# Last stage of an attention and two-expert-layer kernel: tokens taken in the order in which expert tiles complete them, first block prepared beside the last tiles

## The chip, the cores and the metric

The kernel runs on one core of a Trainium2 chip, in one launch. The metric is device time in microseconds (us); lower is better. Several executions are timed, and one further execution is profiled.

## The reference

Three parts follow each other, all in float32:

```
attention:  q, k, v of shape (4, 8, 576, 64); k and v averaged over groups of 8 keys
            x = softmax(q k^T / 8) v, reordered to 2304 tokens x 512
first layer (8 experts, 512 -> 1024 -> 512):
            noisy = x w_gate + log1p(exp(x w_noise)) * noise
            per token the two largest of 8; weights = softmax over these two
            out = sum over the two: weight * (relu(x w1[e]) w2[e])
second layer (4 experts, 512 -> 1024 -> 512), every token through every expert:
            p = probs / sum(probs);  out = sum over e: p[e] * (relu(x w1[e]) w2[e])
```

The second layer treats each token by itself, so its tokens may be taken in any order, if each result row goes to its own token.

## The kernel before

A matmul operand is split into a high part (rounded to the engine's reduced float32) and a low part (the rest), and three products of such parts replace one. "Rounding" and "low part" below mean these two steps. All five engines run one program each, and wait for one another by semaphores; the order of work on an engine is the order in which its block of the kernel is written. SP issues loads and stores. POOL issues the indirect transfers (one row of 2 KB for each of 128 partitions), and computes as well.

**Attention and selection** (0 to about 140 us). Token tiles of 128 go through scores, softmax, values and gate logits. DVE picks the two experts (`select`), counts ranks with small matmuls on PE (`ranks`), and gives each (token, expert) pair a row in a list sorted by expert (`places`). POOL scatters the attention rows to `x_sorted` in DRAM (`scatter`, line 453). DVE then makes a table with one code for each tile of 128 sorted rows: the expert, the weight slot, whether the tile is in use, and which weight pieces POOL must split beside it. `y_places` finds where a pair's result row will stand in `y_sorted`.

**Expert tiles** (about 144 to 645 us). There are 44 places for tiles (`TILES_B`), 36 of which are in use whatever the data (`SURE_TILES`); with this data 40 are. They are unrolled by four (`UNROLL_B`): groups 0 to 8 in a loop, groups 9 and 10 written out, with an If around the work of every tile (`guarded`). In `b_step` of tile j, PE transposes the hidden rows of tile j (`h_turn`, line 751), transposes the rows of tile j+2 (`x_turn`, line 723), computes the up products of tile j+1 (`up`, line 742) and the down products of tile j (`down`, line 768). ACT makes high parts and ReLUs (lines 1050, 1032, 1041), issues row loads and stores (lines 1017, 1057); DVE makes low parts and copies y rows out (lines 1479, 1377, 1490). POOL (`tile_b`) splits the next expert's weights in four pieces (rounding at line 544, low part at line 547), once the expert that used the slot is through: it waits for PE's count of finished tiles (`first`). At the first tile of the last expert POOL also makes the operands of the last stage's first two units (`unit_first`).

**Between the stages.** POOL waits for all y stores and fetches, for each of the six row tiles of block 0 (768 tokens in their original order), the two y rows of every token (`fetch`, line 526). ACT scales the first (`scale_first`, line 1107), DVE adds the second times its weight (`combine`, line 1523), PE transposes the sum (`x2_turn`, line 804), and ACT and DVE make from each pair of row tiles the parts and the sums which the products need (`pair_hi`, `sums_hi`, `pair_sums`, `pair_plain`, `pair_lo`; lines 1115 to 1125 and 1534 to 1555).

**Last stage** (about 678 us to the end). A unit is 256 hidden columns of one expert; there are 16. A pass of units 0 to 15 works on block 0 alone, then the 16 units come again for blocks 1 and 2 together. For each unit and block PE computes seven products (`up`, line 818; a two-by-two scheme with seven products, not eight, of 128 x 384 each, 42 matmuls) and six outputs (`down`, line 845, 36 matmuls). PE's order is up(0), up(1), down(0), up(2), down(1), and so on. Each unit's first product is copied by ACT (`h_hi_d`, line 1135), and PE adds another product into that bank only after this copy; DVE forms the block sums (`hidden`, lines 1570 to 1584), ACT and DVE make the ReLU's parts (lines 1137 to 1143, 1559), and DVE adds each output, times the domain weight, to the result (`accumulate`, line 1602).

The weights of a unit come by SP into `raw`, in two slots. For units from 2 on POOL makes four weight sums (`w1_sums`, lines 469 to 474), ACT rounds (`w1_high`, lines 1151 to 1153; `w2_high`, line 1158), POOL makes the low parts (`w1_low`, line 487; `w2_low`, line 491). `w1_high(n)` waits for `wsum_ok`, the weight sums of unit n. ACT's program of this stage, which sets the order:

```
for s in range(SOLO):
    h_hi_d(s, s % 2)
    ...
    w1_high(s + 2, s % 2, 6 * s + 6)
    if s:
        w2_high((s + 1) % 2, (s + 1) // 2 + 1, BT * s)
```

POOL's, for unit 2: the fetches of row tiles 6 to 8, then `w1_sums(2)`, then `w1_lows(2)`. SP stores block 0's results after step 15 and those of blocks 1 and 2 at the end (`store`, line 314).

## Time and profile before

| | us |
|---|---|
| median of three runs | 1442.73 (1440.98 to 1444.19) |
| profiled execution: time | 1448.34 |
| profiled execution: span, first to last instruction | 1446.6 |
| PE busy in the span | 1352.0 (93%) |
| DVE busy | 703.8 (49%) |
| POOL busy | 642.5 (44%) |
| ACT busy | 396.1 (27%) |
| mean granted TensorE clock | 0.974 of full |

Times below are us from the start of the span. A row of the timeline gives an instruction's start, its duration, its engine, its line in the kernel and what it writes and reads; in square brackets stands how long the engine had been idle, and what ended that. PEld is PE's weight load, SPq and ACTq are transfers that these engines issued. The windows view gives each engine's busy time in a stretch, with the granted clock of TensorE as a share of full speed.

### The profile page before, as it was taken

How to read it: one execution, taken by the hardware profiler on the slowest of the kernel's cores; microseconds unless marked ns; L12 is line 12 of the kernel's file. 1: busy time of each engine (PE TensorE's matmuls, PEld its weight loads, DVE VectorE, ACT ScalarE, POOL GpSimd, SP SyncE). 2: the span in 40 equal slices, each digit the busy share in tenths (PEclk: the TensorE clock that was granted, in tenths of full speed). 3: DMA queues.
4: the chain of work that ended last, by engine and by line, in shares of the span. 5: the costliest groups of instructions: out<-in, count | busy, mean ns of one | idle time of the engine just before them, and what ended most of it. 6: DMA issues, size and time to landing. Idle time of an engine off the chain costs nothing.

```text
span 1446.6 us, 22234 instructions
## 1 busy us (share of the span) xinstructions
PE 1352.0 (93%) x6969; PEld 1188.2 (82%) x6970; DVE 703.8 (49%) x1296; ACT 396.1 (27%) x743; POOL 642.5 (44%) x421
## 2 busy tenths in 40 slices
PE   5882899999999999974999999999999999999999
PEld 5882788888888888863889889888998998998987
DVE  4775422222222222214676785766556556556565
ACT  2451222222222222213443343422223222223211
POOL 2235448265382744705677686632223432223300
PEclk9996999999999999995999999999999999999999
DMA  9937233242332423124222222220000110000002
GB/s 268 286 115 288 75 130 127 70 159 82 121 130 72 159 72 130 60 73 131 73 74 100 91 101 73 73 88 30 30 29 29 39 48 29 29 29 29 15 0 87
DMA packets 64110, 131.91 MB, mean 91 GB/s; under 512 B 4984, under 2 KB 22520, under 8 KB 63992
## 3 DMA queue, kind: packets, MB, share of 16 engines
q1 hardware_dynamic: 45432, 86.79, 17.9%
q0 software_dynamic: 6528, 22.42, 4.9%
q10 hardware_dynamic: 12096, 22.03, 4.6%
q8 instruction: 29, 0.48, 0.1%
q14 instruction: 25, 0.20, 0.0%
HBM read 106.57 MB, written 28.84 MB: 94 GB/s over the span
## 4 chain that ended last, share of the span: by engine, by line
PE 51%; DVE 2%; issue 1%; DMA 0%; ACT 0%; POOL 0%; DVEq 0%; POOLq 0%
PE banks L845 26%; PE banks L818 24%; PE banks L804 1%; DVE acc L1602 0%; DVE x_ops L1555 0%; DVE acc L1523 0%; DMA acc<-y_sorted,y_pos_int 0%; POOL acc L526 0%; DVE hD L1559 0%; DVE x_ops L1552 0%; DVE x_sums L1536 0%; DVE x_ops L1544 0%; DVE x_ops L1546 0%; ACT x_ops L1118 0%; DVE x_sums L1538 0%
## 5 line engine op out<-in xcount | busy, mean ns | idle before, releaser
L845 PE MATMUL banks<-unit_w,hD 128*128 128x512 f32 x1728 | 403.6, 391 | 0.8 <-DVE acc L1602 0.8
L845 PEld LDWEIGHTS banks<-unit_w,hD 128*128 128x128 f32 x1728 | 322.6, 188 | 69.1 <-DVE acc L1602 4.1
L818 PE MATMUL banks<-x_ops,unit_w_ops 128*128 128x384 f32 x2016 | 363.2, 337 | 10.0 <-issue 4.6
L818 PEld LDWEIGHTS banks<-x_ops,unit_w_ops 128*128 128x128 f32 x2016 | 355.2, 190 | 15.9 <-issue 9.0
L1602 DVE SCALAR_TENSOR_TENSOR acc<-banks,prob_norm,acc 128x512 f32<-128x512 f32 x270 | 200.5, 748 | 107.9 <-PE banks L845 107.4
L742 PE MATMUL banks<-expert_w,xT 128*128 (+1 forms) x960 | 231.4, 397 | 1.6 <-DVE xT L1377 1.6
L487 POOL TENSOR_TENSOR unit_w_ops<-raw_weights,unit_w_ops 128x512 fp32r<-128x512 f32 x64 | 67.7, 1080 | 363.5 <-ACT unit_w_ops L1153 363.4
L768 PE MATMUL banks<-expert_w,hT 128*128 (+1 forms) x960 | 224.4, 389 | 2.8 <-issue 2.8
L768 PEld LDWEIGHTS banks<-expert_w,hT 128*128 128x128 f32 x960 | 180.2, 188 | 40.3 <-issue 3.0
L742 PEld LDWEIGHTS banks<-expert_w,xT 128*128 128x128 f32 x960 | 178.6, 189 | 38.9 <-issue 2.1
L1490 DVE COPY y_rows<-banks 128x512 f32<-128x512 f32 x40 | 27.7, 692 | 335.2 <-PE banks L768 335.2
L544 POOL TENSOR_TENSOR expert_w<-raw_weights,zeros 128x2048 f32 x28 | 100.9, 3603 | 188.9 <-PE banks L768 171.0
L547 POOL TENSOR_TENSOR expert_w<-raw_weights,expert_w 128x2048 f32 x28 | 129.1, 4612 | 5.2 <-POOL expert_w L544 5.2
L1559 DVE SCALAR_TENSOR_TENSOR hD<-block_sums,hD 128x384 fp32r<-128x384 f32 x144 | 87.3, 633 | 28.6 <-ACT hD L1137 28.4
L1050 ACT CAST hT<-banks 128x512 fp32r<-128x512 f32 x80 | 43.0, 590 | 205.3 <-PE banks L751 205.3
L1041 ACT ACTIVATE h_rows<-banks 128x512 f32<-128x512 f32 x80 | 43.5, 596 | 178.4 <-PE banks L742 178.4
L491 POOL TENSOR_TENSOR unit_w<-raw_weights,unit_w 128x1024 fp32r<-128x1024 f32 x32 | 77.2, 2413 | 29.7 <-ACT unit_w L1158 29.4
L1135 ACT COPY block_sums<-banks 128x384 f32<-128x384 f32 x48 | 23.1, 481 | 208.5 <-PE banks L818 203.3
L487 POOL TENSOR_TENSOR unit_w_ops<-weight_sums,unit_w_ops 128x1024 fp32r<-128x1024 f32 x32 | 78.8, 2462 | 0.0
L1479 DVE TENSOR_TENSOR hT<-banks,hT 128x512 fp32r<-128x512 f32 x80 | 51.5, 686 | 50.0 <-ACT hT L1050 50.0
L1137 ACT ACTIVATE hD<-block_sums 128x384 fp32r<-128x384 f32 x48 | 25.3, 526 | 159.9 <-DVE block_sums L1576 156.7
L453 POOL DMA_INDIRECT x_sorted<-x_sb,pos_int x36 | 40.7, 1130 | 44.5 <-DVE pos_int L1338 34.8
(179 smaller groups left out, 1162.1 us busy)
## 6 DMA issues: line engine op xcount, KB each, us to landing
raw_weights<-in_w SPq DMA_DIRECT2D x32, 1024.0 KB
raw_weights<-in_w1b SPq DMA_DIRECT2D x32, 512.0 KB, 3.4
raw_weights<-in_w2b SPq DMA_DIRECT2D x32, 512.0 KB, 3.3
x_rows<-x_sorted ACTq DMA_DIRECT2D x44, 256.0 KB, 2.7
y_sorted<-y_rows ACTq DMA_DIRECT2D x40, 256.0 KB, 2.0
out<-acc SPq DMA_DIRECT2D x18, 256.0 KB, 2.0
qT<-in_q SPq DMA_DIRECT2D x3, 1152.0 KB, 16.3
kv_half<-in_k SPq DMA_DIRECT2D x5, 576.0 KB, 11.5
```

The lines of the kernel that those rows point to most:

```text
L487: ins = pool.tensor_tensor(lo, src, hi.bitcast(F32), ALU.subtract)
L491: pool.tensor_tensor(w2o[:, par, 1, :], raw[:, par, 1024:2048], w2o[:, par, 0, :].bitcast(F32), ALU.subtract).then_inc(w2_ok, 1)
L544: pool.tensor_tensor(hi, src, zeros[:, 0:1].to_broadcast([P, 2048]), ALU.add).then_inc(split_no, 1)
L547: pool.tensor_tensor(lo, src, hi.bitcast(F32), ALU.subtract).then_inc(raw_used[r % 2], 1)
L742: mm = pe.matmul(bank[n][:, :], xT[:, u % 2, st, c, :], wall[:, bass.ds(slot, 1), 0, mv, FF * c + 512 * n:FF * c + 512 * n + 512], start=( ...
L768: mm = pe.matmul(bank[5 + u % 2][:, :], hT[:, u % 2, st, c, :], wall[:, bass.ds(slot, 1), 1, mv, D * c:D * c + D], start=(t == 0), stop=(t ...
L818: mm = pe.matmul(dst[:, 0:HALF], w1o[:, par, st, b, c, :], x2o[:, blk, a, mv, c, :], start=(first and t == 0), stop=(t == 5), skip_group_c ...
L845: mm = pe.matmul(bank[5 + t % 3][:, :], hD[:, buf, st, c, P * t:P * t + P], w2o[:, par, mv, D * c:D * c + D], start=(n == 0), stop=(n == 3 ...
L1041: r = act.activation(h_sb[:, 512 * n:512 * n + 512], bank[n][:, :], ACT.Relu)
L1479: d = dve.tensor_tensor(hT[:, u % 2, 1, 4 * n:4 * n + 4, :], bank[2 + n][:, :].rearrange("p (c r) -> p c r", c=4), hT[:, u % 2, 0, 4 * n:4 ...
L1559: dve.scalar_tensor_tensor(out=hD[:, buf, 1, m, at:at + HALF], in0=src, scalar=0.0, in1=hD[:, buf, 0, m, at:at + HALF].bitcast(F32), op0=A ...
L1602: dve.scalar_tensor_tensor(out=to, in0=bank[5 + t % 3][:, :], scalar=p, in1=to, op0=ALU.mult, op1=ALU.add).then_inc(acc_ok, 1)
```

## The change

1. `TILES_B` becomes 43; the groups of unused tiles are written out tile by tile. A skipped store waits for one store less.
2. A token's class is the larger of its two experts. DVE marks the classes, PE counts ranks in class order with 19 small matmuls, DVE turns them into each token's place (`order_i`) ahead of the first tile's low part.
3. A record of nine words for every token (two y positions, two weights, four domain weights, the token's number) is scattered by POOL into DRAM in this order: 18 indirect transfers, six after the first weight piece of tile 0, twelve after tile 3. One load brings them back sorted (`recs`).
4. The last loop group (tiles 32 to 35) is written separately. POOL fetches rows of row tiles 0 to 3 after tile 33's place, 4 and 5 after tile 34's; only tiles 0 to 31 are read for them (`DONE_TILES`). ACT scales and DVE combines them in tiles 33 to 35; PE transposes them (`first_turn`) in tiles 34 and 35, in bank 7; ACT copies the transposed rows to SBUF (`first_copy`).
5. After the last tile's place POOL makes unit 0's up operands, the first block's operands from the copied rows (`first_block`), unit 1's up operands, and the low part of unit 0's down weights, which ACT now rounds after its part of unit 0. The fetches for row tiles 6 to 8 follow.
6. PE goes from the last tile straight into `up(0, 0, 0)`.
7. The results are stored by POOL, scattered by token number. Buffers of the last stage are laid out anew.

The diff, cut to its core:

```diff
-TILES_B = -(-(2 * N // P + EXPERTS - 1) // UNROLL_B) * UNROLL_B
+TILES_B = 2 * N // P + EXPERTS - 1
...
+DONE_TILES = 4 * UNROLL_B * 2
...
+REC = 2 + 2 + EXP2 + 1
...
 def tile_of(n):
     b, i = divmod(n, BT)
-    return BT * b + i // 2 + (0 if i % 2 else 3)
+    return BT * b + (i // 2 + (0 if i % 2 else 3) if b else i)
 def y_row(n, k):
-    place = PLACES[n][k]
-    return acc[:, place // BT, place % BT, :]
+    if n >= BT:
+        return acc[0][:, PLACES[n % BT][k], :]
+    return early[:, n % 4, :] if k else acc[1][:, n, :]
...
+    def rounded(hi, src):
...
+        return pool.tensor_tensor(hi, src, z.to_broadcast(shape), ALU.add)
...
     def unit_first(n):
         pool.wait_ge(w1_in[n], 16)
...
+        w = raw[:, n, 0:1024].rearrange("p (c m f) -> p c m f", c=KD, m=2)
...
+        t1, t2, t3, t4 = (w1f[n][:, t] for t in (T1, T2, T3, T4))
+        pool.tensor_tensor(t3, b22, b12, ALU.subtract)
+        after(pool.tensor_tensor(t1, b12, b11, ALU.subtract))
+        after(pool.tensor_tensor(t2, b22, t1, ALU.subtract))
+        after(pool.tensor_tensor(t4, t2, b21, ALU.subtract))
+        plain, b22_parts, sums = w1_parts(n)
...
+        rounded(plain[0], plain[2])
+        rounded(b22_parts[0], b22_parts[2])
+        after(rounded(sums[0], sums[2]))
+        for hi, lo, src in (plain, b22_parts, sums):
+            ins = pool.tensor_tensor(lo, src, hi.bitcast(F32), ALU.subtract)
+        ins.then_inc(w1_ok, 1)
+    def first_block():
...
+        pool.wait_ge(x2T_ok, 3)
+        rounded(op(A11, 0), quarter(0, 0))
+        after(rounded(op(A12, 0), quarter(0, 1)))
+        pool.tensor_tensor(op(A11, 1), quarter(0, 0), op(A11, 0).bitcast(F32), ALU.subtract)
+        pool.tensor_tensor(op(A12, 1), quarter(0, 1), op(A12, 0).bitcast(F32), ALU.subtract)
+        pool.wait_ge(x2T_ok, BT)
+        after(rounded(op(A22, 0), quarter(1, 1)))
+        pool.tensor_tensor(op(A22, 1), quarter(1, 1), op(A22, 0).bitcast(F32), ALU.subtract)
+        pool.tensor_tensor(total(S3), quarter(0, 0), quarter(1, 0), ALU.subtract)
+        after(pool.tensor_tensor(total(S1), quarter(1, 0), quarter(1, 1), ALU.add))
+        after(pool.tensor_tensor(total(S2), total(S1), quarter(0, 0), ALU.subtract))
+        after(pool.tensor_tensor(total(S4), quarter(0, 1), total(S2), ALU.subtract))
...
+        after(rounded(hi, totals))
+        pool.tensor_tensor(lo, totals, hi.bitcast(F32), ALU.subtract).then_inc(first_x2, 1)
...
-        pool.wait_ge(w2_hi, n - 1)
+        pool.wait_ge(w2_hi, n + 1)
         w2_low(par)
     def fetch(n):
         for kk in range(2):
-            pool.indirect_dma_start(y_row(n, kk), None, y_sorted[:, :],
-                                    bass.IndirectOffsetOnAxis(ap=posy_i[:, tile_of(n), kk:kk + 1], axis=0)
+            pool.indirect_dma_start(y_row(n, kk), None, y_sorted[:, :] if n >= BT else y_sorted[0:DONE_TILES * P, :],
+                                    bass.IndirectOffsetOnAxis(ap=posy_s[:, tile_of(n), kk:kk + 1], axis=0)
                                     ).then_inc(yp_in[n % 6], 16)
+    def sort_records(first, end):
+        for t in range(first, end):
+            pool.indirect_dma_start(records[:, :], bass.IndirectOffsetOnAxis(ap=order_i[:, t:t + 1], axis=0),
+                                    rec[:, t, :], None).then_inc(rec_out, 16)
+    def store(b, step):
+        for t in range(BT):
+            pool.wait_ge(acc_ok, BT * step + t + 1)
+            pool.indirect_dma_start(out[:, :], bass.IndirectOffsetOnAxis(ap=token_s[:, BT * b + t, :], axis=0),
+                                    acc[(b + 1) % 2][:, t, :], None).then_inc(stored, 16)
...
+    tile_b(0, 0)
+    pool.wait_ge(order_ok, 1)
+    pool.wait_ge(wts_ok, len(GROUPS))
+    pool.wait_ge(p_ok, 1)
+    sort_records(0, 6)
+    for u in range(1, UNROLL_B):
         tile_b(0, u)
-    with pool.Fori(1, GROUPS_B) as g:
+    sort_records(6, NT)
+    pool.wait_ge(rec_out, 16 * NT)
+    pool.dma_start(recs[:, :, :].rearrange("p (b t) r -> p b (t r)", b=3),
+                   records.rearrange("(b p t) r -> p b (t r)", b=3, p=P)).then_inc(recs_in, 16)
+    with pool.Fori(1, SURE_GROUPS - 1) as g:
         for u in range(UNROLL_B):
             tile_b(g, u)
+    with pool.Fori(SURE_GROUPS - 1, SURE_GROUPS) as g:
+        tile_b(g, 0)
+        tile_b(g, 1)
+        pool.wait_ge(recs_in, 16)
+        for i in range(2):
+            pool.wait_ge(y_out[i], 16 * DONE_TILES // 2)
+        for n in range(4):
+            fetch(n)
+        tile_b(g, 2)
+        for n in range(4, BT):
+            pool.wait_ge(x2T_ps, n - 3)
+            fetch(n)
+        tile_b(g, 3)
+    for j in range(SURE_TILES, TILES_B):
+        tile_b(*divmod(j, UNROLL_B))
+    unit_first(0)
+    first_block()
+    unit_first(1)
+    w2_of(0, 0)
+    pool.wait_ge(y_ps, TILES_B)
     for i in range(2):
-        pool.wait_ge(y_out[i], 16 * TILES_B // 2)
-    for n in range(BT):
-        fetch(n)
+        pool.wait_ge(y_out[i], 16 * ((TILES_B + 1 - i) // 2))
     for n in range(2, SOLO + 2):
...
-        if n > 2:
-            w2_of(n - 1, (n - 1) % 2)
+        w2_of(n - 1, (n - 1) % 2)
...
+    store(0, SOLO - 1)
...
+    store(1, STEPS - 2)
+    store(2, STEPS - 1)
+    pool.wait_ge(stored, 16 * NT)
...
+    pe.wait_ge(class_ok, 1)
+    pe.matmul(order_cols, upper[:, :], class_b[:, :, :], start=True, stop=False, skip_group_check=True)
+    for j in range(1, NT + 1):
+        mm = pe.matmul(order_cols[:, EXPERTS * j:], ones_b[:, :], class_b[:, 0:NT + 1 - j, :],
+                       start=False, stop=j == NT, skip_group_check=True)
+    mm.then_inc(order_ps, 1)
...
+    def first_turn(n):
+        pe.wait_ge(x2_ok, n + 1)
+        if n:
+            pe.wait_ge(x2T_ok, n)
+        else:
+            pe.wait_ge(order_ok, 1)
+        for c in range(KD):
+            mm = pe.transpose(bank[7][:, P * c:P * c + P], y_row(n, 1)[:, P * c:P * c + P], ident[:, :])
+        mm.then_inc(x2T_ps, 1)
...
+        if len(turns) > 0:
+            first_turn(turns[0])
...
+    with pe.Fori(SURE_GROUPS - 1, SURE_GROUPS) as g:
+        codes[0] = load_code(pe, UNROLL_B * g)
+        b_step(g, 0)
+        b_step(g, 1)
+        b_step(g, 2, sure=True, turns=(0, 1, 2))
+        b_step(g, 3, sure=True, turns=(3, 4, 5))
...
+    pe.wait_ge(w1_ok, 1)
+    pe.wait_ge(first_x2, 1)
+    up(0, 0, 0)
     pe.wait_ge(y_ok, TILES_B)
-    for n in range(BT):
-        x2_turn(n)
...
+    def scale_first(n):
+        act.wait_ge(yp_in[n % 6], 32 * (n // 6 + 1))
+        act.activation(y_row(n, 0), y_row(n, 0), ACT.Copy, scale=wts_s[:, tile_of(n), 0:1]).then_inc(half_ok, 1)
+    def first_copy(n):
+        act.wait_ge(x2T_ps, n + 1)
+        act.copy(acc[1][:, n, :], bank[7][:, :]).then_inc(x2T_ok, 1)
...
+    act.wait_ge(recs_in, 16)
+    with act.Fori(SURE_GROUPS - 1, SURE_GROUPS) as g:
+        b_step(g, 0)
+        b_step(g, 1, rows=((), (), ((scale_first, 0), (scale_first, 1))))
+        b_step(g, 2, sure=True, rows=((), ((first_copy, 0), (scale_first, 2), (scale_first, 3)), ((first_copy, 1),)))
+        b_step(g, 3, sure=True, rows=(((first_copy, 2),), ((first_copy, 3), (scale_first, 4), (scale_first, 5)),
+                           ((first_copy, 4),)))
+    act.wait_ge(y_filled, 16)
     for t in range(2):
         codes[t] = load_code(act, SURE_TILES + t)
...
         h_hi_d(s, s % 2)
+        if s == 0:
+            w2_high(0, 1, 0)
+            for u in range(UNROLL_B):
+                act.wait_ge(xg_in[u], 16 * len(range(u, TILES_B, UNROLL_B)))
         if s in turned:
             pair_hi(turned[s])
             sums_hi(turned[s])
         for n in scaled.get(s, ()):
             scale_first(n)
         w1_high(s + 2, s % 2, 6 * s + 6)
-        if s:
-            w2_high((s + 1) % 2, (s + 1) // 2 + 1, BT * s)
+        w2_high((s + 1) % 2, (s + 1) // 2 + 1, BT * s)
     pair_hi(7)
...
+    dve.tensor_scalar(class_b[:, NT, :], eidx[:, :], 0.0, None, ALU.mult)
+    then(dve.tensor_tensor(cmax[:, :, :], idx[:, :, 0:1], idx[:, :, 1:2], ALU.max))
+    dve.tensor_tensor(class_b[:, 0:NT, :],
+                      eidx[:, :].rearrange("p (s e) -> p s e", s=1).to_broadcast([P, NT, EXPERTS]),
+                      cmax[:, :, :].to_broadcast([P, NT, EXPERTS]), ALU.is_equal).then_inc(class_ok, 1)
...
+    dve.wait_ge(order_ps, 1)
...
+    dve.tensor_copy(order_i[:, :], order_f[:, :]).then_inc(order_ok, 1)
...
+    dve.wait_ge(recs_in, 16)
+    with dve.Fori(SURE_GROUPS - 1, SURE_GROUPS) as g:
+        b_step(g, 0)
+        for u in range(1, UNROLL_B):
+            b_step(g, u, sure=True, rows=(2 * u - 2, 2 * u - 1))
```

## Rows read from the trace of the kernel before

**Rows 1.** Windows: stretch, length, busy us (instructions) per engine, PE clock, DMA share, GB/s.
```profile
649.00:677.00 28.00, 6.66 (x24) 4.29 (x24) 13.35 (x27) 10.45 (x21) 13.39 (x14) 0.50 0.40 114
677.00:684.00 7.00, 6.20 (x22) 6.23 (x23) 1.90 (x4) 0.96 (x2) 5.76 (x7) 0.58 0.66 191
...
700.00:1400.00 700.00, 694.56 (x3499) 625.88 (x3498) 445.31 (x723) 211.71 (x380) 305.26 (x247) 1.00 0.15 51
```

**Rows 2.** Timeline, last tile to first unit: start, us, engine, line, work, [idle before].
```profile
639.53 5.73 PE L768 MATMUL banks<-expert_w,hT 128*128 x24 [2.75 <-issue]
...
651.58 0.99 POOL L526 DMA_INDIRECT acc<-y_sorted,y_pos_int  x1 [34.12 <-ACTq L1084]
...
652.87 0.96 POOL L526 DMA_INDIRECT acc<-y_sorted,y_pos_int  x1 [0.30 <-issue]
...
656.36 0.72 ACT L1107 ACTIVATE acc<-acc,pair_weights 128x512 f32<-128x512 f32 x1 [18.47 <-DMA acc<-y_sorted,y_pos_int]
...
677.80 8.82 PE L818 MATMUL banks<-x_ops,unit_w_ops 128*128 128x384 f32 x36 [2.89 <-issue]
```

**Rows 3.** Timeline, first unit's end and second unit's start.
```profile
687.26 1.33 PE L818 MATMUL banks<-x_ops,unit_w_ops 128*128 128x384 f32 x6 [0.65 <-DVE block_sums L1576]
...
689.78 0.52 ACT L1143 ACTIVATE hD<-block_sums 128x384 fp32r<-128x384 f32 x1
...
690.21 0.60 ACT L1151 CAST unit_w_ops<-raw_weights 128x512 fp32r<-128x512 f32 x1
...
692.15 0.48 ACT L1135 COPY block_sums<-banks 128x384 f32<-128x384 f32 x1
```

**Rows 4.** Timeline of PE: two transposition groups in a tile.
```profile
563.14 0.60 PE L723 MATMUL banks<-ident,x_rows 128*128 128x128 f32 x4
563.49 5.74 PE L742 MATMUL banks<-expert_w,xT 128*128 x24
```

**Rows 5.** Timeline of POOL: last weight piece, first unit's preparation.
```profile
554.91 4.62 POOL L547 TENSOR_TENSOR expert_w<-raw_weights,expert_w 128x2048 f32 x1 [0.19 <-POOL expert_w L544]
...
587.00 0.73 POOL L469 TENSOR_TENSOR weight_sums<-raw_weights 128x256 f32<-128x256 f32 x1 [27.47 <-PE banks L768]
...
597.86 1.90 POOL L507 TENSOR_TENSOR unit_w<-raw_weights,zeros 128x1024 fp32r<-128x1024 f32 x1
```

**Rows 6.** Lines, 600 to 720 us: ACT rounds one unit's down weights.
```profile
L1158 ACT CAST unit_w<-raw_weights 128x1024 fp32r<-128x1024 f32 x1 | 1.1, 1050 | 3.7 <-PE banks L845 3.7
```

**Rows 7.** Timeline of PE: first unit's down outputs, third unit's up products.
```profile
698.69 8.36 PE L845 MATMUL banks<-unit_w,hD 128*128 128x512 f32 x36
706.89 7.48 PE L818 MATMUL banks<-x_ops,unit_w_ops 128*128 128x384 f32 x42
```

**Rows 8.** Timeline of DVE, before and beside the first tile.
```profile
145.45 0.69 DVE L1377 TENSOR_TENSOR xT<-banks,xT 128x512 fp32r<-128x512 f32 x1 [9.51 <-ACT xT L1032]
...
151.55 0.46 DVE L1357 TENSOR_TENSOR logits<-one_hots,cnt 128x288 f32<-128x288 f32 x1
```

**Rows 9.** Timeline of POOL, start of the expert tiles.
```profile
154.20 3.60 POOL L544 TENSOR_TENSOR expert_w<-raw_weights,zeros 128x2048 f32 x1 [17.95 <-issue]
...
170.95 3.60 POOL L544 TENSOR_TENSOR expert_w<-raw_weights,zeros 128x2048 f32 x1 [8.37 <-PE banks L768]
...
219.89 3.60 POOL L544 TENSOR_TENSOR expert_w<-raw_weights,zeros 128x2048 f32 x1 [23.82 <-PE banks L768]
...
281.13 3.60 POOL L544 TENSOR_TENSOR expert_w<-raw_weights,zeros 128x2048 f32 x1 [27.76 <-PE banks L768]
```

**Rows 10.** Source line 453, the attention rows' scatter: durations, landing.
```profile
L453 POOL DMA_INDIRECT x_sorted<-x_sb,pos_int x36: 967/972/3037, 63.2 to 135.1; - x36
...
DMA to landing us min/median/max: 5.4/5.7/5.9
```

**Rows 11.** Timeline, last stores and last accumulation.
```profile
1429.55 15.01 SPq L314 DMA_DIRECT2D out<-acc  x12
...
1443.45 0.75 DVE L1602 SCALAR_TENSOR_TENSOR acc<-banks,prob_norm,acc 128x512 f32<-128x512 f32 x1 [0.61 <-PE banks L845]
```

333 lines of the change are left out of this document (165 added, 168 removed).

## Prediction, made before the changed kernel was run

> **What bounds the kernel now.** I read the windows first. From 700 us on TensorE is busy 694.6 of 700 us at full clock, so there only fewer matmuls would help; at 649 to 684 it is busy 12.9 of 35 us and the granted clock is 0.50, then 0.58 [rows 1]. That hole, between the expert tiles and the last stage, is what a reordering can win. The timeline of the hole comes next: the last real tile's down matmuls end at 645.26; the first fetch is issued at 651.58, when the last stores have landed and four unused tiles are passed; the first scaled row is at 656.36; the first unit's products start at 677.80 [rows 2]. In between, each pair of row tiles goes DMA, ACT, DVE, PE, ACT, DVE. The first unit's last product ends at 688.59 and the third unit's products start at 706.89 [rows 3, 7]. From 706.89 on both kernels issue the same matmuls, so **the change is worth what it takes off 706.89**, less what it costs at the end. I number the second stage's units 0, 1, 2.
>
> **Removed.** Out of the hole go the wait for the last store, six pairs of fetches, six scalings and combinations, the transpositions and the three pair steps: all of 645.26 to 677.80, 32.5 us. They can go because block 0's 768 tokens now have both experts among the tiles below 32.
>
> **Added to the tiles.** Six transposition groups of four. A group of four adds 0.35 us between starts, and is itself 0.60 long [rows 4]: 2.1 to 3.6 us, I take 0.4 each (it lies in a dense stream), **2.4 us**. Their inputs are in time: POOL's last weight piece ends at 559.5 [rows 5], tile 31 ends at 281.1 + 22 x 12.25 = 550.6 [rows 9] and is stored by then, eight fetches at 1.29 us [rows 2] end at 569.9, and the first transposition is due beside tile 34, at some 576. ACT's scalings (0.72 each [rows 2]) stand behind the ReLU of the next tile, with 5.6 us of down matmuls over them; DVE's combinations stand ahead of the y copy, in idle time. Without this cover each would cost its own 0.7 us per row tile.
>
> **PE from the last tile to unit 0.** PE has to pass three unused tiles, with no store and no landing in its way. The rows give 0 as the least and 6.3 (645.26 to 651.58, everything together) as the most; PE's own gaps in such code are 2.75 and 2.89 [rows 2], so I take **2.7**. Unit 0's products would start at 645.3 + 2.4 + 2.7 = 650.4, if POOL has made the operands. POOL: unit 0's up operands took 597.86 - 587.00 = 10.9 us [rows 5], and may start at 587.8 plus seven empty tile heads (0 to 5 us, I take 4): done at 603. The first block: 5,376 elements a partition (three plain quarters of 768, four sums of 768) rounded at 3.60 / 2048 [rows 9], as many subtracted at 4.62 / 2048 [rows 5], 3,072 summed at the dearer 0.73 / 256 [rows 5]: 9.5 + 12.1 + 8.8 = 30 us, done at 633. Unit 1's operands: 644. Both are early, by 17 us and by about 14. After a gap of only 2.7 us I leave the clock at full (tile 39 followed a gap of 2.75 and took the usual time for 24 matmuls), so unit 0 takes 7.5 as unit 2 does [rows 7]: 650.4 to **657.9**.
>
> **The new wait.** Here most of the gain is given back. Unit 0's down weights and the fetches of rows 6 to 8 used to be done beside the tiles and beside unit 0. Now POOL's order is: low part of unit 0's down weights (it waits for ACT's rounding, which stands behind all of unit 0's ReLUs), six fetches, unit 2's weight sums. And ACT's order is: round unit 0's down weights, **wait for unit 2's weight sums**, round them, round unit 1's down weights, and only then copy unit 1's first product (h_hi_d, line 1135), without which PE can't add the second product into that bank. Behind ACT's wait stand DVE's sums for unit 1 and PE from unit 1's fifth product on. In us from 657.9: ReLUs 1.7 (688.59 to 690.30 [rows 3]), ACT rounding 1.05 [rows 6], POOL low part 2.3 (half of 4.62 [rows 5]), six fetches 5 x 1.29 + 0.99 = 7.4 [rows 2], four sums at 0.73 = 2.9 [rows 5], ACT rounding 1.9 (690.21 to 692.15 [rows 3]), 1.05, the copy 0.48: 18.8, so **676.7**. Unit 1's rest: 18 of 42 matmuls at 7.48 / 42 are 3.2 us; the most is 6.5 (692.15 to 698.69 [rows 3, 7]). I take 3.2, and for the clock 2.4 more: PE stands still for over 10 us first, and coming out of the old hole 36 matmuls took 8.82 [rows 2] where 36 at full clock take 6.4 [rows 7]. Unit 0's down outputs take 8.2 [rows 7]. Unit 2 starts at 676.7 + 3.2 + 2.4 + 8.2 = 690.5 against 706.89: **16.4 us earlier**. Its own operands (POOL's low parts, about 4.5 us after ACT's) are there by 680.
>
> **The start.** DVE gets about ten small instructions; the like of them, with 288 elements, took 0.46 [rows 8], so at most 5 us, in 9.51 us of idle [rows 8] in which PE, too, has nothing to do for its 19 small matmuls: nothing, on the path. POOL scatters 18 records of 128 x 36 bytes. The row scatter repeats after 1.29 at best, and took 3.04 at most [rows 2, 10]. Six lie in the 8.37 us ahead of 170.95; twelve and a landing (15.5 + 5.9 [rows 10]) after the end of three more pieces (170.95 + 3 x 8.37 = 196.1) reach 217.5, ahead of 219.89 [rows 9]: nothing. One load of 256 KB less to y_sorted's tail is also nothing I can place.
>
> **The stores.** SP's 18 become POOL's, by token number. The last twelve follow one accumulation each, 15.01 / 11 = 1.36 apart [rows 11], POOL needs 1.29: it keeps up. After the last accumulation (1444.20) the span has 2.4 us. A fetch needs 3.5 from its issue to its user [rows 2], an attention scatter landed after 5.7 [rows 10], in loaded queues. So 1.1 to 4.3 us more; I take **1.5**, as the queues are idle there. The Trainium skill, "DMA: Bandwidth & Descriptors", Specifications, puts the first byte at about 1 us from GpSimd and 0.6 from the other queues; by that alone the end would be 0.4 longer and the sum 1.1 better. Block 0's six stores in mid-stage have a whole down and up ahead of DVE's wait for them: nothing.
>
> **Sum.** 16.4 - 1.5 = 14.9. The profiled execution took 1448.34 (span 1446.6), 5.6 over the median of three, 1442.73; I take the difference over unchanged: **1427.8**.
>
> **Rivals.** (1) *The chain through ACT doesn't hold PE*: ACT or POOL have done those steps before unit 0 ends. Then unit 1 follows in about a microsecond and unit 2 starts at some 675: 30 us in all, 1412. The order of the code speaks against it. (2) *POOL is late*: the block's operands have row pitches that these rows don't have. From 1.4 times my 41 us on PE waits; at 1.6 times it is 7 us, 1435. For: it is the slowest engine per element here; against: 17 us of slack. (3) *The records are slow.* All 18 at 3.04: the pieces shift by 9.7, and POOL is free at 248.1 instead of 219.89. The third expert's four pieces take 33.5 and are due at 281.1 - 11.4 = 269.7, so 16.3 of these 28.2 us are hidden and 11.9 are not: 1440. Against: only one of 36 rows was that long. The Trainium skill, "DMA: Bandwidth & Descriptors", Specifications, says that below 512 bytes a DMA reads, modifies and writes; a record's row has 36. No scatter of such rows is in this trace. (4) *Slower: the stores bound the end.* At c us between POOL's stores, the first at 1413.2, the end is 1413.2 + 11c + 5.7; it passes 1446.6 from c = 2.5 on, and at 3.04 it is 5.8 over: 1448.5. For: one scatter took it; against: that was in full queues, while here a mean of 1.3 is all that is needed. (5) *It isn't done as said*: the transpositions stall the tiles by as much as they save, and the time stays.
>
> **How the numbers follow.** Forecast 0.76; (1) 0.08; (2) 0.06; (3) 0.04; (4) 0.04; (5) 0.02. Unknown terms: PE's gap -2.7 to +3.6, unit 1's rest -2.4 to +3.3, the end -0.4 to +2.8, fetches in a burst +2, the median itself 1.7. Together about 8 to either side, which takes in (2) and leaves out (1), (3) and (4): 1419 to 1436. No change that can be told is within 0.2% (2.9 us). Faster: the forecast, (1), (2), and half of (3): 0.92; same: 0.04; slower: 0.04.
>
> **What would show it.** Right: TensorE starts unit 0 near 650; fetches of rows 6 to 8 around 663 to 670, and in this time a gap of some 12 us inside unit 1, ended through ACT's copy of line 1135; a granted clock that falls there and is back some 5 us later; unit 2 near 690. Wrong: no gap in unit 1 (rival 1); PE waiting for the first block's operands (2); the third expert's up matmuls waiting for POOL (3); stores over 2.5 us apart (4); or a second gap after 690, which would mean that POOL doesn't catch up.

## The result: faster by 0.3%, some 13 us above the forecast time

Over 20 runs the changed kernel has a median of 1440.88 us (1434.69 to 1444.73), the kernel before, over 20 runs beside it, 1445.1 (1439.7 to 1450.5). The ratio is 0.9966 (95%: 0.9955 to 0.9977), some 4.9 us. That is faster by more than 0.2%, as forecast, but the forecast was 1427.8 and its range ended at 1436: the time lies above it. The gain is a third of the 14.9 us that were forecast. The profiled execution took 1441.72 (span 1439.3, mean granted clock 0.976), where before took 1448.34 (1446.6, 0.974).

I split both spans at two events, the first weight piece on POOL and the end of the last accumulation on DVE (the last instruction of both kernels that computes):

| stretch, us | before | after | difference | forecast |
|---|---|---|---|---|
| start of span to first weight piece on POOL | 154.20 | 148.78 | -5.4 | 0 |
| first weight piece to end of last accumulation | 1290.0 | 1277.8 | -12.2 | -16.4 |
| last accumulation to end of span | 2.4 | 12.7 | +10.3 | +1.5 |
| span | 1446.6 | 1439.3 | -7.3 | -14.9 |

The middle line is the change at work, and it gave three quarters of its forecast. It repeats: in five profiles that differ at most in the last stores the stretch takes 1277.8 to 1280.3 us, in the two with the old order 1290.0 and 1293.2. The last line took most of it back. The first is worth less than it looks: in ten profiles of kernels with the new order that first piece starts anywhere from 144.8 to 151.5 (mean 147.5), in the two of kernels with the old order at 154.2 and 149.4.

The windows of the kernel after, in the stretch where before had its hole [rows 1] (columns as there):

```profile
640.00:650.00 10.00, 6.56 (x25) 5.61 (x25) 0.69 (x1) 0.48 (x1) 8.24 (x7) 0.84 0.11 38
650.00:660.00 10.00, 8.74 (x50) 8.45 (x50) 4.74 (x9) 2.94 (x5) 1.41 (x1) 0.99 0.13 45
660.00:670.00 10.00, 1.68 (x10) 1.36 (x8) 0.00 (x0) 0.00 (x0) 8.31 (x10) 0.69 0.64 201
670.00:680.00 10.00, 5.29 (x17) 5.29 (x18) 3.08 (x6) 4.21 (x7) 7.78 (x6) 0.50 0.09 27
680.00:690.00 10.00, 10.00 (x46) 8.60 (x46) 8.06 (x13) 5.00 (x8) 7.93 (x8) 0.96 0.26 88
710.00:1400.00 690.00, 684.98 (x3452) 617.82 (x3451) 437.64 (x708) 201.78 (x363) 294.62 (x240) 1.00 0.15 49
```

TensorE now works up to 660, then does 1.68 of 10 us and 5.29 of the next 10, the latter at a granted clock of 0.50. The hole of 649 to 684 [rows 1] has become one of 661 to 675. From 710 on TensorE has nothing to win, as before.

The timeline shows what ends this new hole (start, us, engine, line, work, idle before and its releaser):

```profile
643.66 0.69 DVE L1649 COPY y_rows<-banks 128x512 f32<-128x512 f32 x1 [7.68 <-PE banks L886]
647.06 0.98 PE L958 MATMUL banks<-x_ops,unit_w_hi 128*128 128x384 f32 x2 [3.44 <-PEq L285]
...
657.48 1.03 ACT L1306 CAST unit_w<-raw_weights 128x1024 fp32r<-128x1024 f32 x1
658.59 2.43 POOL L523 TENSOR_TENSOR unit_w<-raw_weights,unit_w 128x1024 fp32r<-128x1024 f32 x1 [10.19 <-ACT unit_w L1306]
661.16 0.96 POOL L595 DMA_INDIRECT acc<-y_sorted,sorted_record  x1
...
667.43 0.95 POOL L595 DMA_INDIRECT acc<-y_sorted,sorted_record  x1 [0.30 <-issue]
...
670.55 0.72 POOL L506 TENSOR_TENSOR weight_sums<-weight_sums,raw_weights 128x256 f32<-128x256 f32 x1
671.47 0.62 ACT L1298 CAST unit_w_hi<-raw_weights 128x512 fp32r<-128x512 f32 x1 [12.96 <-POOL weight_sums L506]
...
673.24 1.04 ACT L1306 CAST unit_w<-raw_weights 128x1024 fp32r<-128x1024 f32 x1
...
674.19 0.47 ACT L1282 COPY block_sums<-banks 128x384 f32<-128x384 f32 x1
...
674.71 1.01 PE L958 MATMUL banks<-x_ops,unit_w_hi 128*128 128x384 f32 x2 [13.03 <-ACT block_sums L1282]
```

Read it from the bottom. TensorE waited 13.03 us for ACT's copy of unit 1's first product. ACT had stood 12.96 us until POOL's last weight sum for unit 2. POOL had done, one after another, unit 0's low part (for which it had waited 10.19 us until ACT's rounding), six fetches of rows for block 1 and four sums. None of POOL's work in that chain is work for unit 1. This is the wait that the prediction named: from the last product of unit 0 (656.01) to the end of the copy (674.66) are 18.65 us, forecast 18.8.

The end of the kernel, timeline and window (compare [rows 11]):

```profile
1425.70 0.97 POOL L607 DMA_INDIRECT out<-acc,sorted_record  x1 [0.45 <-DVE acc L1769]
1425.85 0.75 DVE L1769 SCALAR_TENSOR_TENSOR acc<-banks,sorted_record,acc 128x512 f32<-128x512 f32 x1 [0.61 <-PE banks L985]
1427.06 0.97 POOL L607 DMA_INDIRECT out<-acc,sorted_record  x1 [0.39 <-issue]
```

```profile
1426.00:1439.00 13.00, 0.00 (x0) 0.00 (x0) 0.60 (x1) 0.00 (x0) 1.65 (x2) 0.59 0.14 55
```

The last accumulation ends at 1426.60 and the last store is issued by 1428.03. Then 11.3 us pass in which no engine computes and nothing is issued. In the 13 us of the window TensorE is not busy at all.

Two suspects of the prediction are cleared by the source view of the two new scatters, that of the records (line 601) and that of the output rows (line 607):

```profile
L601 POOL DMA_INDIRECT token_records<-token_record,token_order x18: 964/970/985, 157.4 to 205.1; - x18
...
DMA to landing us min/median/max: 2.1/2.9/5.3
```

```profile
L607 POOL DMA_INDIRECT out<-acc,sorted_record x18: 967/974/1169, 929.7 to 1427.1; - x18
...
DMA to landing us min/median/max: 2.7/2.7/2.9
```

No record took over 0.985 us on POOL, and they landed after 2.9 in the middle. The output stores landed after 2.7 to 2.9. So of the 11.3 us at the end at most 2.9 are the data's way; some 8.4 are something else. The trace names it, though no view shows it: from 1429.96 on, when the last landing has been waited for, POOL executes the DRAIN that closes its program. It lasts 9.14 us, and 0.24 us after its end the span ends. DVE's program closes with a DRAIN too, and that is over 0.05 us after the last accumulation.

### The profile page after: what moved, and what is told of

It reads as the page before. It is cut to its first block, busy times and chain, and to the rows that moved or that the text cites. A ratio compares the mean times of both kernels' runs of the same rounds, so it can differ in the third digit from the quotient of the medians.

```text
span 1439.3 us, 22170 instructions
## 1 busy us (share of the span) xinstructions
PE 1350.9 (94%) x6988; PEld 1190.7 (83%) x6989; DVE 698.7 (49%) x1282; ACT 394.2 (27%) x736; POOL 703.6 (49%) x469
## 4 chain that ended last, share of the span: by engine, by line
PE 83%; DVE 5%; POOL 5%; issue 3%; DMA 1%; ACT 1%; POOLq 1%; SPq 0%; ACTq 0%; DVEq 0%
PE banks L985 26%; PE banks L958 23%; PE banks L860 13%; PE banks L886 13%; PE banks L869 2%; PE banks L760 1%; PE banks L841 1%; DMA kv_half<-in_v 1%; PE banks L738 1%; POOL x_sorted L486 1%; POOL x_ops L530 1%; POOL unit_w_lo L549 1%; PE banks L748 1%; DVE acc L1769 1%; POOL unit_w_hi L530 0%
## 5 line engine op out<-in xcount | busy, mean ns | idle before, releaser
L958 PE MATMUL banks<-x_ops,unit_w_hi 128*128 128x384 f32 x1344 | 345.5, 338 | 22.6 <-ACT block_sums L1282 13.0
L958 PEld LDWEIGHTS banks<-x_ops,unit_w_hi 128*128 128x128 f32 x1344 | 245.9, 190 | 28.4 <-ACT block_sums L1282 13.3
L1769 DVE SCALAR_TENSOR_TENSOR acc<-banks,sorted_record,acc 128x512 f32<-128x512 f32 x270 | 200.5, 747 | 105.6 <-PE banks L985 105.5
L519 POOL TENSOR_TENSOR unit_w_lo<-raw_weights,unit_w_hi 128x512 fp32r<-128x512 f32 (+1 forms) x60 | 64.1, 1091 | 340.4 <-ACT unit_w_hi L1300 340.4
L958 PE MATMUL banks<-x_ops,unit_w_lo 128*128 128x384 f32 x672 | 226.7, 337 | 0.0
L958 PEld LDWEIGHTS banks<-x_ops,unit_w_lo 128*128 128x128 f32 x672 | 127.4, 190 | 0.0
L1726 DVE SCALAR_TENSOR_TENSOR hD<-block_sums,hD 128x384 fp32r<-128x384 f32 x144 | 92.4, 669 | 28.6 <-ACT hD L1284 28.4
L519 POOL TENSOR_TENSOR unit_w_lo<-weight_sums,unit_w_hi 128x1024 fp32r<-128x1024 f32 x30 | 74.0, 2467 | 0.0
```

The costliest lines, as they stand in the source:

```text
L519: ins = pool.tensor_tensor(lo, src, hi.bitcast(F32), ALU.subtract)
L958: mm = pe.matmul(dst[:, 0:HALF], (w1h, w1l)[st][par][:, b, c, :], x2o[blk][:, a, mv, c, :], start=(first and t == 0), stop=(t == 5), skip_ ...
L1726: dve.scalar_tensor_tensor(out=hD[:, buf, 1, m, at:at + HALF], in0=src, scalar=0.0, in1=hD[:, buf, 0, m, at:at + HALF].bitcast(F32), op0=A ...
L1769: dve.scalar_tensor_tensor(out=to, in0=bank[5 + t % 3][:, :], scalar=p, in1=to, op0=ALU.mult, op1=ALU.add).then_inc(acc_ok, 1)
```

## Experiments

### The stores away from POOL: the last twelve, then the last six

Theory A holds that it is POOL, through the stores that it issues, that makes the end late. In the first kernel SP issues the last twelve stores, in the second POOL issues block 1's six and SP block 2's six. Both kernels write the rows concerned in plain token slots of a spare buffer, so those output rows are left out.

```diff
 # SP, after its last weight load
+for b, step in ((1, STEPS - 2), (2, STEPS - 1)):   # second kernel: ((2, STEPS - 1),)
+    for t in range(BT):
+        sp.wait_ge(acc_ok, BT * step + t + 1)
+        sp.dma_start(out_v[:, BT * b + t, :], acc[(b + 1) % 2][:, t, :]).then_inc(S("sp_stored"), 16)
+sp.wait_ge(S("sp_stored"), 16 * 12)                # second kernel: 16 * 6
+sp.wait_ge(stored, 16 * (NT - 12))                 # second kernel: NT - 6
 # POOL
-store(1, STEPS - 2)                                # second kernel: stays
-store(2, STEPS - 1)
-pool.wait_ge(stored, 16 * NT)
```

> The changed kernel, but the last twelve stores (blocks 1 and 2) are plain stores issued by SP, in the blocks' own row order, into a spare DRAM buffer and not to each token's row of the result; block 0 is still scattered by POOL. Theory A (what is lost at the end belongs to POOL's having issued the last transfers): the stretch from the last accumulation (1426.6 in the changed kernel) to the end of the span, 12.7 us there, is back at the 2.4 us of the kernel before, so the time is 10.3 us below the changed kernel's, about 0.990 of the kernel before. Theory B (the end of the span has another cause, the closing of any engine or the new last stage itself): the stretch stays near 12.7 and the ratio near 0.997.

> The changed kernel, but only the last six stores (block 2) are plain stores by SP, into the spare buffer; block 1's six are scattered by POOL, whose last issue is then near 1420, some 8 us before SP's last. Theory A1 (POOL needs a fixed time, about 11 us from its last issue to its end, whatever else goes on): the end comes at about 1420 + 1 + 11 = 1432, 5 us after the last accumulation and not 12.7. Theory A2 (it begins only when the program of all engines is through): 12.7 as in the changed kernel. Theory B: 12.7 as well.

Measured: with twelve on SP 1430.51 (1429.16 to 1434.78), ratio to before 0.9906 (0.9878 to 0.9934); with six on each queue 1433.13 (1430.21 to 1437.8), 0.9914 (0.9887 to 0.9942). The end of the two timelines, twelve first:

```profile
1410.37 15.00 SPq L436 DMA_DIRECT2D spare_out<-acc  x12
...
1424.27 0.75 DVE L1774 SCALAR_TENSOR_TENSOR acc<-banks,sorted_record,acc 128x512 f32<-128x512 f32 x1 [0.61 <-PE banks L990]
```

```profile
1421.00 7.12 SPq L436 DMA_DIRECT2D spare_out<-acc  x6
...
1427.03 0.75 DVE L1775 SCALAR_TENSOR_TENSOR acc<-banks,sorted_record,acc 128x512 f32<-128x512 f32 x1 [0.61 <-PE banks L991]
```

The spans end at 1427.5 and 1431.0, so 2.5 and 3.2 us after the last accumulation, where it was 12.7. So it is POOL that made the end late. The second kernel says more. Its POOL has issued its last store by 1421.16, and in the trace its closing DRAIN is over at 1430.02, 8.9 us later; that was expected at about 11. SP's later stores, out by 1428.12, were waited for until 1430.77, so here SP ends the span and not POOL. What POOL does after its last store runs beside the others, and is paid only if POOL stops last.

### The wait for the last store moved from POOL to SP

POOL still issues all eighteen stores, and only the wait for their landing moves.

```diff
 # SP, at its end
+sp.wait_ge(stored, 16 * NT)
 # POOL
 store(2, STEPS - 1)
-pool.wait_ge(stored, 16 * NT)
```

> The changed kernel, all stores scattered by POOL as there; only the last wait, for the landing of all eighteen, is moved from POOL to SP, so that POOL's program ends with its last issue. If the 12.7 us tail is landing (2.7) and then a closing of POOL that starts after its wait, the tail falls to the larger of the two, about 10; if the closing itself contains the landing or the wait isn't what starts it, it stays at 12.7.

Measured: 1439.73 (1433.81 to 1442.61), ratio 0.9954 (0.9936 to 0.9973).

```profile
1426.28 0.75 DVE L1769 SCALAR_TENSOR_TENSOR acc<-banks,sorted_record,acc 128x512 f32<-128x512 f32 x1 [0.61 <-PE banks L985]
1427.49 0.97 POOL L608 DMA_INDIRECT out<-acc,sorted_record  x1 [0.39 <-issue]
```

The span is 1437.9: 9.4 us after the end of that issue instead of 11.3, and 10.9 after the last accumulation, where about 10 was expected. The wait for the landing was 1.9 of it; the rest is POOL's closing DRAIN, which ends at 1437.61 in this trace. This is read from one profile each: the ratio, 0.9954, can't be told from the changed kernel's 0.9966.

### One plain store on POOL in the kernel before

The reverse: nothing of the change, but the very last of the eighteen stores is issued by POOL, as an ordinary store and not a scatter (the edit in short).

```diff
 # SP
-store(2, STEPS - 1)
+for t in range(BT - 1): ...    # five of block 2's six, as before
 # POOL, at its end
+pool.wait_ge(acc_ok, BT * STEPS)
+pool.dma_start(out_rows_of_the_last_tile, acc[:, 1, BT - 1, :]).then_inc(S("pool_stored"), 16)
+pool.wait_ge(S("pool_stored"), 16)
```

> The kernel before, with one edit: the very last of its eighteen stores is issued by POOL (a plain store, no index table), which waits for it; all others stay with SP. Theory A, sharpened by the first runs (POOL closes 8 to 9 us after the wait behind its last transfer, whatever kind that is): last accumulation to end of span goes from 2.4 us to between 11 and 13, so the ratio to the kernel before is about 1.006. Rival (the tail needs the scatter by index): it stays near 3.5, ratio 1.000 to 1.001. Beside it: where does the first POOL weight piece start? 154.2 in the one profile of the kernel before, 144.8 to 148.8 in five profiles of the changed kernel and its variants. If the change made that difference, it is near 154 here; if it is chance, it may lie anywhere from 145 to 154.

Measured: 1453.88 (1450.52 to 1456.64), ratio 1.0048 (1.0016 to 1.008).

```profile
1441.86 0.75 DVE L1608 SCALAR_TENSOR_TENSOR acc<-banks,prob_norm,acc 128x512 f32<-128x512 f32 x1 [0.61 <-PE banks L851]
1442.90 0.59 POOL L616 DMA_DIRECT2D out<-acc  x1 [44.40 <-DVE acc L1608]
```

The span is 1452.2: 9.6 us after the last accumulation where before has 2.4, and 8.7 after the end of the issue. One store of the eighteen costs the kernel before 7.2 us in the profile, 6.9 by the ratio. So neither a scatter nor many stores are needed for a late end. But 9.6 lies below the 11 to 13 that were expected, as the closing DRAIN is shorter here. The traces have it for every kernel; six of them:

| kernel | POOL's last work | its end (of a wait: start of DRAIN), us | end of DRAIN, us | between, us | end of span |
|---|---|---|---|---|---|
| before | low part of weights | 1400.09 | 1406.57 | 6.5 | 1446.64 |
| before, one store on POOL | wait for a plain store | 1445.42 | 1451.95 | 6.5 | 1452.19 |
| changed, twelve stores on SP | low part of weights | 1380.91 | 1389.42 | 8.5 | 1427.47 |
| changed, six stores on SP | scatter | 1421.15 | 1430.02 | 8.9 | 1431.00 |
| changed, wait on SP | scatter | 1428.46 | 1437.61 | 9.1 | 1437.85 |
| changed | wait for the scatters | 1429.96 | 1439.10 | 9.1 | 1439.34 |

The first and the third row decide what the runs alone left open. There POOL's last work is a computation, and its last DMA lies far back, yet the DRAIN takes 6.5 and 8.5 us all the same. So what is paid is not the price of a DMA at the end: it is POOL's closing, which follows its last work or wait of any kind, and which came to stand at the end of the span when the stores were moved. No run was made in which POOL ends last on a computation. Why the closing takes 6.5 us in the kernel before and 8.5 to 9.1 in the others is open.

### The six fetches and unit 2's sums ahead of unit 0's down weights

Now the other part, the 13.03 us in unit 1. POOL is idle for 10.19 us ahead of unit 0's low part; here it does the fetches and the sums in that time.

```diff
 unit_first(1)
-w2_of(0, 0)
 pool.wait_ge(y_ps, TILES_B)
 ...                             # the landing of the last y tiles, as before
+pool.wait_ge(x2T_ps, BT)
+for r in range(BT, BT + 3):
+    fetch(r)
+w1_sums(2, 0, 2)
+w2_of(0, 0)
 ...                             # and both are left out where they stood, in the loop at n == 2
```

> The changed kernel with POOL's order altered behind unit 1's operands: the six fetches of row tiles 6 to 8 and unit 2's weight sums come ahead of the low part of unit 0's down weights, in the 10.2 us in which POOL waited there. Theory of the new wait (ACT's wait for unit 2's sums holds PE inside unit 1 for 13.0 us, and the clock falls in it): the gap is gone, unit 2 starts near 674 instead of 688.7, and the time is 13 to 15 us below the changed kernel's, about 0.987 of the kernel before. Rival (PE would have stood still there anyway, for DVE or the first rows): the gap moves and less than 4 us are won.

Measured: 1427.44 (1425.57 to 1430.11), ratio 0.9875 (0.9848 to 0.9902). Timeline of PE, then the windows:

```profile
663.70 0.62 PE L957 MATMUL banks<-x_ops,unit_w_hi 128*128 128x384 f32 x2 [0.49 <-ACT block_sums L1281]
```

```profile
660.00:670.00 10.00, 9.51 (x51) 8.64 (x50) 6.10 (x10) 5.52 (x11) 10.00 (x7) 1.00 0.27 85
670.00:680.00 10.00, 9.99 (x50) 8.72 (x49) 7.82 (x12) 4.21 (x7) 7.93 (x7) 1.00 0.24 74
```

The gap in unit 1 is 0.49 us, and the granted clock stays at 1.00 where it had been 0.69 and 0.50. From tile 39's end to the end of unit 0's down outputs it takes 30.6 us instead of 45.4. The tail is unchanged, 12.7, and from the last issue to the end of the span again 11.3. So the two causes, POOL's order in unit 1 and POOL's closing at the end, are independent.

### The sums ahead of the fetches

A smaller edit in the same place: POOL's order after unit 0's low part becomes sums, fetches. ACT's wait should end six fetches earlier.

```diff
 if n == 2:
     pool.wait_ge(x2T_ps, BT)
+    w1_sums(2, 0, 2)
     for r in range(BT, BT + 3):
         fetch(r)
-w1_sums(n, n % 2, n // 2 + 1)
+else:
+    w1_sums(n, n % 2, n // 2 + 1)
```

> The changed kernel with one swap on POOL: unit 2's weight sums come ahead of the six fetches of row tiles 6 to 8, everything else as it is. By the chain as predicted (the fetches are 7.2 us of the 13.0 us in which PE stands still inside unit 1), the gap falls to about 5.8 us, and the clock probably keeps its level; 7 to 10 us below the changed kernel, ratio about 0.991. If another wait ends last there, the gap falls by less.

Measured: 1443.02 (1438.36 to 1445.94), ratio 0.9983 (0.9964 to 1.0002), where some 0.991 was expected: no gain over the changed kernel. The gap shrank as expected, from 13.03 to 5.64 us; but tile 39 to the end of unit 0's down outputs takes 44.2 us, and another profile of the unedited changed kernel has 44.2 as well. The timeline of PE, a window, and the timelines of DVE and POOL show where the gain went:

```profile
665.96 1.01 PE L960 MATMUL banks<-x_ops,unit_w_hi 128*128 128x384 f32 x2 [5.64 <-ACT block_sums L1284]
...
680.82 5.49 PE L987 MATMUL banks<-unit_w,hD 128*128 128x512 f32 x12 [4.25 <-DVE acc L1774]
```

```profile
680.80:686.30 5.50, 5.48 (x13) 4.34 (x14) 4.04 (x5) 0.80 (x1) 4.63 (x3) 0.50 0.01 3
```

```profile
673.18 5.92 DVE L1728 SCALAR_TENSOR_TENSOR hD<-block_sums,hD 128x384 fp32r<-128x384 f32 x1
...
673.18 6.92 DVE L1728 SCALAR_TENSOR_TENSOR hD<-block_sums,hD 128x384 fp32r<-128x384 f32 x2
680.03 0.74 DVE L1774 TENSOR_SCALAR acc<-banks,sorted_record 128x512 f32<-128x512 f32 x1
```

```profile
671.86 2.40 POOL L519 TENSOR_TENSOR unit_w_lo<-weight_sums,unit_w_hi 128x1024 fp32r<-128x1024 f32 x1
674.23 2.42 POOL L523 TENSOR_TENSOR unit_w<-raw_weights,unit_w 128x1024 fp32r<-128x1024 f32 x1
...
677.98 0.71 POOL L504 TENSOR_TENSOR weight_sums<-raw_weights,weight_sums 128x256 f32<-128x256 f32 x1
678.77 0.92 POOL L506 TENSOR_TENSOR weight_sums<-weight_sums,raw_weights 128x256 f32<-128x256 f32 x1
```

The third fence has one row twice, alone and merged with the next. Two DVE instructions that usually take 0.55 us each took 6.92 together, the first of them 5.92 (the longest at this line; the median is 0.55). They read two SBUF tensors; the 48 instructions of the same line that read a PSUM bank and one SBUF tensor never took more than 0.56. POOL ran eight instructions in a row from 669.90 to 679.69, with one gap, of 0.08 us, at 678.69. DVE's long instruction ended at 679.11, 0.42 us after that gap began. TensorE waited 4.25 us for a bank that DVE had to free, and came out of this wait at a granted clock of 0.50: its next 12 matmuls took 5.49 us, where the 24 ahead of the wait had taken 5.64. The wait and this half speed, some 2.7 us, used up nearly all of the 7.4 us by which the gap in unit 1 had shrunk. My expectation had no term for either.

### The same, with a pause for POOL

Theory P says that POOL's unbroken run holds DVE. Here POOL waits, ahead of the low part of unit 1's down weights, until DVE has made all eight low parts of the hidden rows, four of unit 0 and four of unit 1. It is the kernel above with two more lines:

```diff
+if n == 2:
+    pool.wait_ge(hD_lo, 8)
 w2_of(n - 1, (n - 1) % 2)
```

> The kernel of the run e7_sums_first with one wait more: POOL holds the low part of unit 1's down weights until DVE has made unit 1's four low parts. Theory P (in e7 a DVE instruction with two SBUF inputs, line 1728, could not start while POOL ran its instructions without a pause; it took 5.9 us for 0.55, and PE stood still for 4.25 us behind it): the pause lets DVE through, its longest there is at most 2.4 us above 0.55, PE's gap of 4.25 us is gone, and the time is some 4 us or more below e7's. Rival (the gap in e7 had another cause): PE's gap stays, or moves to POOL's later low part, and the time is e7's or above it.

> The kernel of e7_sums_first once more, on the same chip as f1_sums_first_pool_pause and the changed kernel. Its ten runs lay in two groups, near 1438.5 and near 1445. If the DVE wait depends on how the instructions happen to fall, two groups again, and the long DVE instruction here or a longer one; if the groups were chance of the chip, one.

> The changed kernel, unaltered, beside the two above: ratio 0.9966 again within its interval. Its profile also tells what of the first one was chance: whether the first weight piece on POOL starts again near 148.8 (154.2 and 149.4 in the two profiles of kernels with the old last stage), and whether the last real tile's down matmuls again run at the lower clock (7.3 us for 24, against 5.7).

Measured, all three beside the same runs of before: with the pause 1434.3 (1433.12 to 1439.88), ratio 0.9926 (0.9898 to 0.9954); the swap alone, again, 1442.53 and 0.9964 (0.9942 to 0.9987); the changed kernel, again, 1443.13 and 0.9976 (0.9955 to 0.9996). With the pause, PE, DVE and POOL:

```profile
676.50 1.65 PE L989 MATMUL banks<-unit_w,hD 128*128 128x512 f32 x6 [1.24 <-DVE acc L1776]
```

```profile
670.52 2.21 DVE L1730 SCALAR_TENSOR_TENSOR hD<-block_sums,hD 128x384 fp32r<-128x384 f32 x2
```

```profile
672.80 2.43 POOL L523 TENSOR_TENSOR unit_w<-raw_weights,unit_w 128x1024 fp32r<-128x1024 f32 x1 [0.97 <-DVE hD L1730]
```

A pause of 0.97 us in POOL shortens the pair of DVE instructions from 6.92 to 2.21 us and TensorE's gap from 4.25 to 1.24, which is less but not gone; the clock stays at 1.00 behind it. Tile 39 to the end of unit 0's down outputs takes 38.3 us instead of 44.2, and the median is 8.2 below the swap's beside it (the intervals of the two ratios just overlap). Theory P holds. The first of the pair took 1.74 us and ended at 672.26, again 0.42 us after POOL stopped, at 671.84. The swap alone had its long instruction again, 6.07 us, which ended 0.42 us after the first gap of 0.08 us in POOL's run, and its gap on TensorE, 4.40 us. The two groups that I expected of it did not come: its eleven runs lie from 1434.56 to 1445.26 with no clear break. The pause cures one place only: one unit later, in the same run, the pair takes 3.68 us and TensorE waits 2.47.

### Early fetches, and the last block left in token order

The last kernel takes what the others showed. The first 1,536 tokens are ordered by when their expert tiles are done; the last 768 stay in token order, so that SP can store them with plain, strided stores and POOL's last DMA lies a block earlier. The early fetches are in it too. It leans on the data more than the changed kernel does: block 0 needs 768 tokens with both experts among the first six out of 1,536 (here there are 785), not out of 2,304.

```diff
+dve.tensor_scalar(class_b[:, 2 * BT:NT + 1, :], ..., 0.0, None, ALU.mult)   # no class for the last block
-dve.tensor_copy(order_i[:, :], order_f[:, :]).then_inc(order_ok, 1)
+dve.tensor_copy(order_i[:, 2 * BT:NT], rec[:, 2 * BT:NT, REC - 1].bitcast(I32))
+dve.tensor_copy(order_i[:, 0:2 * BT], order_f[:, 0:2 * BT]).then_inc(order_ok, 1)
 ...                             # the early fetches as above, and shorter bounds of the scatters
 # SP
+for t in range(BT):
+    sp.wait_ge(acc_ok, BT * (STEPS - 1) + t + 1)
+    sp.dma_start(out_v[:, t, :], acc[1][:, t, :]).then_inc(S("sp_stored"), 16)
+...                             # SP waits for the landing of its six stores and of POOL's twelve
 # POOL
-store(2, STEPS - 1)
-pool.wait_ge(stored, 16 * NT)
```

> The version which the first runs point to: the early fetches and sums of the run e4_early_fetch, and a token order in which only the first 1536 tokens are ordered by class while the last 768 stay in place, so that block 2's results need no scatter and SP stores them with plain strided stores; POOL scatters blocks 0 and 1. Everything is computed. (With this data 785 of the first 1536 tokens have both experts among the first six, so block 0 can still be filled from tiles 0 to 31.) By the run e2_pool6_sp6 the tail should be about 3.2 us and not 12.7: 9 to 10 us below e4_early_fetch, about 1418, ratio 0.981. If the strided stores (rows 12 KB apart) land later than plain ones, less.

Measured: 1418.49 (1417.08 to 1423.43), ratio 0.9821 (0.9789 to 0.9853): 1.8% faster than before and the fastest kernel of the study.

```profile
1406.60 7.13 SPq L434 DMA_DIRECT2D out<-acc  x6
...
1412.62 0.75 DVE L1775 SCALAR_TENSOR_TENSOR acc<-banks,sorted_record,acc 128x512 f32<-128x512 f32 x1 [0.61 <-PE banks L988]
```

The last accumulation ends at 1413.37 and the span at 1416.5, 3.1 us later. Against the kernel with early fetches alone, whose tail is 12.7, that is 9.6; the spans differ by 10.1. In the trace POOL's DRAIN is over at 1415.61 and SP's wait for its stores at 1416.31, so again SP ends the span.

## Why the prediction was wrong

**The step that failed** is the last term of the sum, "So 1.1 to 4.3 us more; I take **1.5**, as the queues are idle there." Measured: 10.3. Not only the value but the upper bound was wrong, because the step priced a store by what can be seen of it in mid-kernel, its issue and its landing. Those were right (issue 0.97, landing 2.7 to 2.9). From the last accumulation to the end of the wait for the landing were 3.4 us, one more than the kernel before's whole 2.4. (As for the bounds: 5.7 less 2.4 is 3.3, so the 4.3 doesn't follow from its rows.) What was missing is a term: POOL's closing, which the sum put at nothing. It is a DRAIN of 9.14 us, and the span ends 0.24 after it. In the kernel before the same closing is over at 1406.57, 40 us ahead of the end, beside other work, and the views that I read don't list it. Twelve stores on SP bring the tail from 12.7 to 2.5 us; one plain store on POOL in the kernel before brings it from 2.4 to 9.6. By the rule of the Trainium skill that I cited, "DMA: Bandwidth & Descriptors", Specifications, the GpSimd path costs 0.4 us more than the other; that speaks of the first byte. The landings differ by 0.7 us here (2.0 for SP's output stores before, 2.7 for POOL's after), and the runs show that neither is what is paid at the end.

**Step by step**, the rest:

- *Unit 2 16.4 us earlier.* From tile 39's end to the end of unit 0's down outputs the kernel before takes 61.8 us (645.26 to 707.05), after 45.4 (643.6 to 689.07): 16.4 less, but the forecast had 18.8 there, of which the transposition groups took 2.4 back. Those are in the tiles: from the copy of tile 9's y rows to that of tile 39's, 364.5 became 368.4, 3.9 more, of which the groups are about 2.3 (0.35 to 0.44 each) and 1.6 the slower tile 39, below. Together -12.5; the stretch as a whole has -12.2.
- *PE's gap 2.7 before unit 0, clock at full.* The gap was 3.44, and the clock was not at full: the first products of unit 0 take 0.84 us a pair where later ones take 0.51, and the unit took 8.95 instead of 7.5. This and the gap are 2.2 of the missing 3.9. The reason given, that tile 39 "took the usual time" after a gap of 2.75, rested on one profile: in ten of the twelve profiles of this study the same 24 matmuls after the same gap take some 7.3 us (granted clock 0.77 in the changed kernel), in two (before is one of them) 5.73 (1.00). One other profile with the old order has 7.3 and one with the new 5.73, so the change doesn't decide it; what does, no run shows.
- *POOL.* Its start at 596.87 was later than my 592, the block took 29.6 us (607.90 to 637.48, forecast 30), and both it and unit 1's operands were early, the block by 9.6 us. Rival 2 is out.
- *The new wait.* 18.65 us against 18.8, and unit 1's rest 6.0 against 5.6: right in mechanism and size. The experiments confirm the chain from both sides: without POOL's fetches in it the gap is 0.49, with only the sums ahead of them 5.64.
- *The records, DVE's small instructions.* Nothing on the path, as forecast: the eighteen records are done by 206.0, and rival 3's long ones did not occur.
- *The stores' spacing.* Rival 4 had the right place and the wrong mechanism. It let the stores bound the end by their spacing, which remained at 1.3 to 1.4 us, and would have given no loss of its own without a slow scatter.
- *The base.* The kernel before has 1445.1 in this comparison, 1442.73 in the three runs that the forecast counted from: 2.4 us of the error.

So of the error of 13.1 us 8.8 are the end, 4.2 the stretch before it (3.9 of them the hole) and 2.4 the base. That is 2.3 too much: these come from the profiles, and the medians moved 2.3 us further than the two stretches explain. The start, earlier in most profiles, may be their place.

**Open.** Runs of one kernel differ by 10 us and more. In the changed kernel's repetition four of eleven lie at 1438 to 1439, the rest at 1441.7 to 1445.1, and the ten runs with the swap part in a like way; its twenty first runs do not. The slower runs have the lower mean granted clock: 0.975 to 0.977 in these four, 0.970 to 0.975 in the rest. The repetition's profile, a slow one (1445.1), has the lower clock near the start: 0.91 against 0.97 of the changed kernel's first profile in the first 60 us, 0.96 against 1.00 in the next 40. Why, I don't know. Whether some of the 5.4 us at the start are real stays open too, with only two profiles of the old order. And what the DRAIN waits for, the trace doesn't say.

## What to carry to other kernels

A kernel in which POOL is the last engine to stop paid 7 to 10 us here, with one store moved to it as with all eighteen. What counts is where POOL's last work or wait ends: with its last store issued 6.6 us ahead of the last accumulation (in the kernel with six stores on SP and in the last one) its closing was over before SP's stores had landed. If need be, leave the last block in an order that SP can store. When a stage is moved forward, ask of every engine in the chain whether what stands ahead of the awaited step is meant for it: the 13 us gap was a copy behind a rounding behind sums behind fetches for a later block, and reordering one queue gave it back. A burst on POOL without a pause held DVE's instructions on two SBUF tensors here, and a short wait in POOL's order made the whole faster.
